# Token blocks of 256 and 320, small first attention passes in batch 0, and a first layer without a loop

**Profile.** One profiled execution on the slowest core, in us unless ns is written; L12 is line 12 of the kernel. 1 busy time (PEld: TensorE's weight loads), 2 busy tenths in 40 slices (PEclk: granted clock), 3 DMA queues, 4 the chain that ended last, 5 costly groups with the idle time before them and its releaser, 6 DMA issues.

```text
span 1076.5 us, 23216 instructions
## 1 busy us (share of the span) xinstructions
PE 1021.1 (95%) x7521; PEld 1002.6 (93%) x7521; DVE 645.0 (60%) x1661; ACT 504.3 (47%) x1220; POOL 581.9 (54%) x597
## 2 busy tenths in 40 slices
PE   3759999999999999999999998999999999999998
PEld 2649999989999989999999998999999999999998
DVE  6857757746676576677477447555554454454554
ACT  6855657545566355575465225333333323232322
POOL 4977767647866576776578347432323323232322
PEclk9999999999999999999999999999999999999999
DMA  7742243322342232332222514010101010101000
GB/s 204 210 144 73 63 112 92 83 65 69 77 118 72 66 91 61 92 100 74 88 70 57 208 60 142 1 45 1 44 0 44 0 44 0 44 0 44 0 22 22
DMA packets 38751, 75.45 MB, mean 70 GB/s; under 512 B 5824, under 2 KB 23168, under 8 KB 38656
## 3 DMA queue, kind: packets, MB, share of 16 engines
q1 hardware_dynamic: 38656, 74.27, 23.9%
HBM read 59.95 MB, written 14.16 MB: 69 GB/s over the span
## 4 chain that ended last, share of the span: by engine, by line
PE 84%; POOL 6%; issue 4%; DVE 3%; ACT 2%; DMA 0%; SPq 0%; ACTq 0%; DVEq 0%; POOLq 0%
PE ps_u L573 37%; PE ps_u L559 33%; PE ps_t L524 5%; PE ps_o L540 4%; PE ps_s L511 3%; POOL prob L894 2%; PE ps_s L513 2%; POOL g_lo L909 1%; ACT prob L637 1%; POOL w_lo L920 1%; POOL k_ex L879 1%; POOL prob L892 0%; DVE g_tmp L778 0%; DMA w_stage<-w 0%; DVE g_tmp L793 0%
## 5 line engine op out<-in xcount | busy, mean ns | idle before, releaser
L909 POOL TENSOR_TENSOR g_lo<-g_tmp,g_hi 128x288 fp32r<-128x288 f32 x256 | 209.8, 826 | 334.9 <-ACT g_hi L661 334.9
L559 PE MATMUL ps_u<-x_hi,w_hi 128*128 128x288 f32 x1024 | 307.9, 301 | 12.3 <-POOL w_lo L920 5.8
L573 PE MATMUL ps_u<-g_hi,w_hi 128*128 128x288 f32 x1024 | 307.6, 300 | 2.3 <-POOL g_lo L909 2.3
L573 PE MATMUL ps_u<-g_hi,w_lo 128*128 128x288 f32 x1024 | 303.6, 296 | 0.0
L559 PE MATMUL ps_u<-x_lo,w_hi 128*128 128x288 f32 x1024 | 302.8, 296 | 0.0
L559 PE MATMUL ps_u<-x_hi,w_lo 128*128 128x288 f32 x1024 | 302.4, 295 | 0.0
L573 PE MATMUL ps_u<-g_lo,w_hi 128*128 128x288 f32 x1024 | 299.9, 293 | 0.0
L559 PEld LDWEIGHTS ps_u<-x_hi,w_hi 128*128 128x128 f32 x1024 | 193.3, 189 | 14.7 <-issue 9.7
L573 PEld LDWEIGHTS ps_u<-g_hi,w_hi 128*128 128x128 f32 x1024 | 193.4, 189 | 3.3 <-POOL g_lo L909 2.5
L573 PEld LDWEIGHTS ps_u<-g_lo,w_hi 128*128 128x128 f32 x1024 | 195.4, 191 | 0.3
L559 PEld LDWEIGHTS ps_u<-x_lo,w_hi 128*128 128x128 f32 x1024 | 193.6, 189 | 0.9
(11 more groups left out here) (59 smaller groups left out, 1539.2 us busy)
## 6 DMA issues: line engine op xcount, KB each, us to landing
qk_raw<-qk SPq DMA_DIRECT2D x128, 192.0 KB, 3.4
w_stage<-w SPq DMA_DIRECT2D x32, 512.0 KB, 4.4
v_raw<-v SPq DMA_DIRECT2D x32, 160.0 KB, 3.0
y_scratch<-y_sum SPq DMA_DIRECT2D x8, 576.0 KB, 3.3
y<-y_sum SPq DMA_DIRECT2D x8, 576.0 KB, 2.9
x_raw<-x_scratch SPq DMA_DIRECT2D x8, 432.0 KB, 3.5
x_raw<-y_scratch SPq DMA_DIRECT2D x8, 432.0 KB, 3.5
v_raw<-v SPq DMA_DIRECT2D x32, 96.0 KB, 3.2
```

The lines of the kernel that those rows point to most:

```text
L559: last = nc.tensor.matmul(ps_u[:, u % 2, 0:BLK], w[:, fc, P * k:P * k + P], x[:, k, :], start=(k == 0 and x is x_hi and w is w_hi), stop=( ...
L573: last = nc.tensor.matmul(ps_u[:, u % 2, 0:BLK], w[:, fc, DM + P * m:DM + P * m + P], x[:, c, :], start=(c == 0 and w is w_hi and x is g_h ...
L909: nc.gpsimd.tensor_tensor(g_lo[:, fc % HALF, :], g_tmp[:, fc % RING, :], g_hi[:, fc % HALF, :].bitcast(F32), ALU.subtract).then_inc(s_glo, 1)
```

**Old kernel.**

| what | before |
|---|---|
| median of 3 executions | 1076.91 us (1076.14 to 1077.58) |
| profiled execution, its own time / span | 1078.35 us / 1076.5 us |
| TensorE busy | 1021.1 us, 95% |
| VectorE / ScalarE / GpSimd busy | 645.0 / 504.3 / 581.9 us |
| TensorE's share of the chain that ended last | 84% |
| TensorE's first layer 1 matmul | at 77.11 us |
| TensorE idle before 100 us / in the whole span | 36.2 / 55.4 us |
| x_raw loads, issue to landing, median | 3.5 us |

**Reference program.**

```python
scores = scale * q @ k.T;  cum = cumsum(log(clip(f, 1e-4, 1)))
attn = softmax(where(causal, -1e9, scores + cum[:, None] - cum[None, :]))
x = (attn @ v)                                    # to (2304, 512)
h = x @ w_in;  x = (max(h, 0) + alpha * min(h, 0)) @ w_out       # layer 1
h = x @ w2_in                                                    # layer 2
g = where(h >= 1, h, where(h <= -1, 0, (h + 1) ** 2 / 4));  out = g @ w2_out
```

**Change tried.** Layer 1's blocks have 256 and 320 tokens by turns; layer 2's stay at 288. In batch 0 the first passes cover queries 0 to 255 (two tiles) and the last ones 256 to 575 (three tiles); the other batches keep 384 and 192. The last tile is rows 448 to 575, whole, not 64 rows. Each weight chunk is loaded straight into a slot of its own, in which its low part is then written (`w_raw` lies on `w_lo`); TensorE waits for each chunk on its own. In the same way `x_raw` lies on `x_lo`, so that a load of x waits until the block before has done its hidden units; the first passes of batch 0 write x into `x_raw` on the chip. GpSimd's normalization uses a two-tensor multiply for all tiles. The loop of layer 1 is written out. The list of steps gets new places.

```diff
-BLK = S // 2
-PASS_TILES = [(0, 1, 2), (3, 4)]
-PASS_Q = [(0, 3 * P), (3 * P, S)]
+SPLIT_X = 2 * P
+BLK = S // 2
+BASE = [min(P * i, S - P) for i in range(QT)]
+SHAPES = [
+    [first_shape(2 * P, (0, 1), (0, P),
+                 [[(0, 0, 0), (1, P, 2 * P)]]),
+     last_shape(2 * P, (2, 3, 4), (0, KEYS[2], KEYS[2] + KEYS[3]),
+                [[(0, 2 * P, 0), (3, 3 * P, S - 2 * P)],
+                 [(4, 4 * P, P // 2), (1, 2 * P, P)],
+                 [(2, 2 * P, 0)]])],
...
 def pass_steps(n):
+    s, h = n // H, n % H
+    if s == 0:
+        time, slot = SET0_LAST - (H - 1 - h) * SET0_EVERY, SET0_EVERY
+    elif s == 1:
+        time, slot = SET1_FIRST + h * SET1_EVERY, SET1_EVERY
+    else:
+        time, slot = PER_BLOCK * (s - 1) + SET_FIRST + h * SET_EVERY, SET_SLOT
...
+    for part, (high, low) in enumerate(X_FIRST):
+        steps += [(high, ("x_high", 1, part)), (low, ("x_low", 1, part))]
+    for c in range(FC):
+        if c < W1_FIRST:
+            time, lag = SET0_LAST - (H - (H * c + H // 2) / W1_FIRST + W1_BEFORE) * SET0_EVERY, W1_LAG * SET0_EVERY
...
+        steps += [(time, ("w_high", c)), (time + lag, ("w_low", c))]
+        steps += [(time - W1_AHEAD, ("load_w1", c))] if c > 0 else []
...
+        def width(T):
+            return (SPLIT_X if T % 2 == 1 else S - SPLIT_X) if isinstance(T, int) and T <= NBLK else BLK
...
             def x_raw_free(T, part):
-                ge(sp, s_xlo[part], T - 1)
+                sp.wait_ge(s_u, UNITS * T - KC)
+                sp.wait_ge(s_xlo[part], T - 1)
...
             def load_w1(c):
-                if c >= STAGE1:
-                    w_low_wait(sp, c - STAGE1)
-                sp.dma_start(w_stage1[:, c % STAGE1, :], w1[c, :, :]).then_inc(s_wst1[c % STAGE1], 16)
+                if c >= W1_SEMS:
+                    sp.wait_ge(s_whi, c - W1_SEMS + 1)
+                sp.dma_start(w_raw[:, c, :], w1[c, :, :]).then_inc(s_w1[c % W1_SEMS], 16)
...
-            w_low_wait(pe, FC - 2)
-            w_low_wait(pe, FC - 1)
-            with pe.Fori(0, B - 1) as b:
-                turn_of_loop(b, 2)
-            turn_of_loop(B - 1, 1)
+            for what in layer1_steps():
...
+                if kind in ("hidden", "out"):
+                    block_step(what[1], (kind, what[2], what[3]), 0 if what[1] == 1 else None)
...
             def x_high(T, part):
-                act.wait_ge(s_x_in[part], 16 * T + 16 * part)
+                if isinstance(T, int) and T == 1:
+                    act.wait_ge(s_join, 2 * k1)
+                else:
+                    act.wait_ge(s_x_in[part], 16 * T - 16)
...
-                        t = prob[0:ROWS[i], buf, OFF[i]:OFF[i] + KEYS[i]]
-                        r = rden[0:ROWS[i], buf, i:i + 1]
-                        if i == PASS_TILES[p][0]:
-                            last = nc.gpsimd.tensor_tensor(t, t, r.to_broadcast([ROWS[i], KEYS[i]]), ALU.mult)
-                        else:
-                            last = nc.gpsimd.tensor_scalar(t, t, r, None, ALU.mult)
+                        t = prob[:, buf, off:off + KEYS[at]]
+                        last = nc.gpsimd.tensor_tensor(t, t, rden[:, buf, at:at + 1].to_broadcast([P, KEYS[at]]), ALU.mult)
```

More of the change, by code:

```diff
@@ L18 @@
+from collections import namedtuple
 from contextlib import ExitStack
@@ L31 @@
 NH = B * H
-NPASS = 2 * H
+SETS = 2 * B
+NPASS = SETS * H
 KC = DM // P
@@ L35 @@
 HALF = FC // 2
-BLK = S // 2
[L37 to L41, removed]
-PASS_TILES = [(0, 1, 2), (3, 4)]
-PASS_Q = [(0, 3 * P), (3 * P, S)]
[L46 to L53, removed]
+KT = (S + P - 1) // P
 SCALE = D ** -0.5
@@ L56, with first_shape, last_shape, shape_of @@
 FMIN, EPS = 1e-4, 1e-9
-X_PARTS = [(0, 3), (3, KC)]
-STAGE1 = 4
+SPLIT_X = 2 * P
+NBLK = 2 * B
+BLK = S // 2
+WIDTH = max(SPLIT_X, S - SPLIT_X, BLK)
+UNITS = 2 * (HALF + KC)
+X_PARTS = [(0, 3), (3, KC)]
+QT = 5
+BASE = [min(P * i, S - P) for i in range(QT)]
+KEYS = [base + P for base in BASE]
+WIDE = BASE[-1]
+Shape = namedtuple("Shape", "tiles off q0 q1 kw first cols q_at k_at groups")
+def first_shape(q, tiles, off, groups):
+    return Shape(tiles, off, 0, q, q, 0, 2 * q, 0, q, groups)
+def last_shape(q, tiles, off, groups):
+    return Shape(tiles, off, q, S, S, q, 2 * S - q, S, 0, groups)
+SHAPES = [
[5 more added lines that the diff above has]
+                 [(2, 2 * P, 0)]])],
+    [first_shape(3 * P, (0, 1, 2), (0, P, 3 * P),
+                 [[(0, 0, 0)],
+                  [(1, P, 0), (2, 2 * P, 2 * P)]]),
+     last_shape(3 * P, (3, 4), (KEYS[2], KEYS[2] + KEYS[3]),
+                [[(0, 3 * P, 0), (1, 3 * P, S - 3 * P)],
+                 [(4, 4 * P, P // 2), (2, 3 * P, P), (3, 3 * P, P + S - 3 * P)]])],
+]
+PAD = KEYS[2] + KEYS[3] + KEYS[4]
+PCOLS = KEYS[2] + KEYS[3] + KT * P
+QW = max(shape.q1 - shape.q0 for pair in SHAPES for shape in pair)
+QK_COLS = max(shape.cols for pair in SHAPES for shape in pair)
+def shape_of(n):
+    return SHAPES[n >= 2 * H][n // H % 2]
+def span_of(shape, g):
+    return min(at for _, _, at in shape.groups[g]), max(at + shape.q1 - q0 for _, q0, at in shape.groups[g])
+def tiles(n):
+    return sum(len(shape_of(k).tiles) for k in range(n))
+def groups(n):
+    return sum(len(shape_of(k).groups) for k in range(n))
+def score_plan():
+    plan, last_use, bank, count = [], [0, 0], 0, 0
+    for n in range(NPASS):
+        plan.append([])
+        for i in shape_of(n).tiles:
+            banks = (0, 1) if KEYS[i] > 512 else (bank,)
+            plan[n].append((banks, max(last_use[k] for k in banks)))
+            count += 1
+            for k in banks:
+                last_use[k] = count
+            bank = 1 - bank if len(banks) == 1 else 0
+    return plan
+SCORE = score_plan()
+W1_SEMS = 8
+W1_FIRST = 16
 STAGE2 = 8
@@ L61 @@
 RING = 4
[L62 to L71, removed]
 PIECES = [
@@ L149 @@
[L149 to L167, removed]
@@ L170, in in_order @@
[L170 to L185, removed]
@@ L211, in refill_steps @@
     return steps + [(None, FC + HALF - 1)] if T == NBLK else steps
[L214 to L221, removed]
+WHEN = [
+    {
+        "load_qk": [-2.6], "load_cum": [-2.5], "load_v": [-1.5],
+        "high": [-1.3], "k_low": [-1.05], "q_low": [-1.05],
+        "score": [-0.8, -0.78], "reduce": [-0.72, -0.62], "exp": [-0.65, -0.5],
+        "v_high": [-0.45], "v_low": [-0.15], "rden": [-0.3], "norm": [-0.25],
+        "turn": [0.0], "evacuate": [0.1], "pt_low": [0.22], "value": [0.35], "fetch": [0.5], "join": [0.6],
+    },
+    {
+        "load_qk": [-3.0], "load_cum": [-2.7], "load_v": [-0.95],
+        "high": [-2.3], "k_low": [-2.0], "q_low": [-2.0],
+        "score": [-1.6, -1.55, -1.15], "reduce": [-1.35, -1.15, -0.85], "exp": [-1.15, -0.95, -0.65],
+        "v_high": [0.1], "v_low": [0.2], "rden": [-0.5], "norm": [-0.4],
+        "turn": [0.0, 0.05, 0.45], "evacuate": [0.15, 0.25, 0.65], "pt_low": [0.25, 0.35, 0.75],
+        "value": [0.5, 0.6, 1.0], "fetch": [1.15], "join": [1.25], "store_x": [1.35],
+    },
+    {
+        "load_qk": [-3.2], "load_cum": [-2.9], "load_v": [-1.3],
+        "high": [-2.4], "k_low": [-2.1], "q_low": [-2.1],
+        "score": [-1.75, -1.7, -1.3], "reduce": [-1.5, -1.4, -1.0], "exp": [-1.3, -1.2, -0.75],
+        "v_high": [-0.2], "v_low": [-0.1], "rden": [-0.55], "norm": [-0.45],
+        "turn": [0.0, 0.05], "evacuate": [0.2, 0.25], "pt_low": [0.35, 0.45], "value": [0.6, 0.7],
+        "fetch": [0.9], "join": [1.05], "store_x": [1.2],
+    },
+    {
+        "load_qk": [-3.0], "load_cum": [-2.7], "load_v": [-1.3],
+        "high": [-2.3], "k_low": [-2.0], "q_low": [-2.0],
+        "score": [-1.6, -1.25], "reduce": [-1.35, -0.95], "exp": [-1.1, -0.7],
+        "v_high": [-0.2], "v_low": [-0.1], "rden": [-0.5], "norm": [-0.4],
+        "turn": [0.05, 0.1], "evacuate": [0.3, 0.35], "pt_low": [0.45, 0.55], "value": [0.7, 0.8],
+        "fetch": [1.0], "join": [1.15], "store_x": [1.3],
+    },
+]
@@ new lines, with pass_steps @@
+LOADS = ("load_qk", "load_cum", "load_v")
+KINDS = set().union(*WHEN)
+PER_BLOCK = len(block_steps())
+SET0_LAST, SET0_EVERY = -1.0, 2.4
+SET1_FIRST, SET1_EVERY = 4.6, 2.7
+SET_FIRST, SET_EVERY, SET_SLOT = -4.0, 3.75, 2.8
+W1_BEFORE, W1_LAG, W1_AHEAD = 0.9, 0.4, 3.5
+W1_LATER, W1_LATER_EVERY, W1_LATER_LAG = 0.5, 1.5, 0.7
+ACTIVATE, G_HIGH, G_LOW, SUM = 1.1, 1.6, 2.2, 0.9
+X_LOAD = (6.8, 2.6)
+X_HIGH, X_LOW = (5.0, 1.0), (4.4, 0.3)
+X_FIRST = ((-1.5, -1.4), (0.5, 0.6))
+Y_STORE = 1.5
+def pass_steps(n):
+    s, h = n // H, n % H
[5 more added lines that the diff above has]
+        time, slot = PER_BLOCK * (s - 1) + SET_FIRST + h * SET_EVERY, SET_SLOT
+    return [(time + at * slot, (kind, n, i))
+            for kind, times in WHEN[s if s < 2 else 2 + s % 2].items() for i, at in enumerate(times)]
@@ L222, in turn_steps, with layer1_steps @@
+def layer1_steps():
+    steps = []
+    for n in range(NPASS):
+        steps += [(time, step) for time, step in pass_steps(n) if n > 1 or step[0] not in LOADS]
```

(260 more changed lines are left out.)

309 lines of the change are left out of this document (132 added, 177 removed).

**Forecast.** TensorE sets the time from block 1 on; ahead of it, loads floor the start near 58 us. 1076.9 - 16 (earlier start) + 8 (moved tile) - 3.3 (stalls) = 1065.6 us; predicted 1065 us, range 1054 to 1078 us.

**After the run.** The kernel now needs 6.2% more time.

The changed kernel took 1142.3 us (median of 4 executions, 1140.76 to 1146.34) against 1076.62 us: a ratio of 1.0615, 95% interval 1.0584 to 1.0645. Its profiled execution took 1141.01 us, with a span of 1139.2 us.

What follows compares the result with a forecast made beforehand.

Steps and rivals of the forecast that it cites:

- The loads need some 50 us at 208 GB/s, so block 1 can start near 61 us: Ahead of block 1: 8.4 MB of weights and smaller q, k, v floor the start near 58 us; 61 us taken.
- Passes without their largest tile are shorter, so the start moves 16 us ahead: Ahead of block 1: eight passes lose their largest tile, about a third of three engines' attention work; start 16 us earlier.
- The two-tensor multiply is cheap, 0.40 us for the first tile against 3.61 us for the two others: GpSimd's normalization ahead of block 1: the two-tensor multiply takes 0.40 us for the first tile, the two others 3.61 us.
- The tile moved into block 1 costs 8 us of TensorE there: 64 instructions at 129 ns: Inside block 1: the third tile's work returns, some eight matmuls or transposes a head, 64 at 129 ns, adding 8 us.
- The written-out loop saves two stalls of TensorE, 3.3 us: Layer 1's loop: writing it out saves the two stalls without a releaser, 3.3 us.
- The way to the other side: At 15 block changes: loading and splitting x sticks out 1.5 us each, 22 us, ending near 1088 us; slower 0.15.

**Why the prediction was wrong.**

The main cause of the measured outcome is a line that the prediction did not weigh: q and k of a head, two copies, come by one transfer whose outer dimension is two, where they came by two transfers of 64 partitions. With two transfers put back alone the changed kernel took 1087.4 us instead of 1142.3, so this line costs 55 of the 66 us. Put alone into the kernel before, it made 1218.5 us of 1077, in one execution. While such a transfer runs alone the DMA moves some 50 GB/s with 0.13 of it busy, about two of 16 engines, and what is issued beside it lands late too: a 144 KB store that is the same in both kernels took 9.9 us instead of 2.0, and 2.6 us with two transfers.

A smaller cause is the order of the steps ahead of block 1: with it changed too, the kernel took 1077.2 us, 10.2 us less.

Step by step, with what the prediction said first:

- *The loads need some 50 us at 208 GB/s, so block 1 can start near 61 us.* This step failed, and it made most of the loss. The rate had been measured with loads shaped otherwise, and was carried over to the changed kernel without looking at the shape of its loads. Measured: 131 GB/s ahead of block 1 (194 before), whose first matmul came at 91.8 us, 14.7 us later than before; and behind it 48 us more (1047.4 against 999.4 us), of which 38.7 us go with two transfers (1008.7 us). The step alone did not set the sign: with two transfers the kernel was still slower than before, by 1%.
- *Passes without their largest tile are shorter, so the start moves 16 us ahead.* This failed on its own as well. The work did shrink: VectorE's until block 1 was 38.0 us and not 56.0, ScalarE's 44.2 and not 58.4, GpSimd's 38.3 and not 53.2. But with two transfers put back, block 1 still started at 76.4 us, only 0.7 us ahead. Work taken away was counted as time, and the order of what is left was not looked at: it puts a head's scores behind the transposes of the head before, and the heads followed one another as a chain of 7.2 us each, with no engine busy over 58%. With a head's loads of q and k, splits, scores, maxima and exponentials placed about half the distance between two heads earlier, and its normalization a quarter, the start was at 65.5 us, 11.6 us ahead, and the kernel took 1077.2 us, level with before (ratio 0.9992 to 1.0011).
- *The two-tensor multiply is cheap, 0.40 us for the first tile against 3.61 us for the two others.* The two rows are not of one size: they have 128 and 640 columns. At the same shape, 128x384, it took 826 ns against 1348 ns, so it is cheaper, by less than the rows suggest.
- *The tile moved into block 1 costs 8 us of TensorE there: 64 instructions at 129 ns.* The sum held: from block 1 on TensorE is busy 988.1 to 989.1 us in the two kernels with two transfers, against 979.5 us, so 8.5 to 9.5 us more, while the feed-forward's matmuls stay at 856 to 857 us in all three. How it is made up did not: net, 41 instructions more stand there, not 64, which makes 0.21 to 0.23 us for each and not 0.129; that the two errors cancel is luck. This price is why an earlier start of 11.6 us brought a span only 1.7 us shorter (11.6 less 9.9 us of longer rest).
- *The written-out loop saves two stalls of TensorE, 3.3 us.* The two waits are gone, but TensorE's idle time from block 1 on is 20.2 to 20.6 us in the two kernels with two transfers and was 19.9 us before. Other waits took the place: 5.2 to 5.5 us for score maxima where it had been 2.6 us, and 2.8 us for the activations of hidden units where it had been 0.3 us. Net, nothing.
- *The way to the other side: x loaded only after the hidden units of the block before.* It did not come about. With one transfer as with two, TensorE waits 0.2 us in all for the low part of x. The kernel became slower by another way, which the prediction did not name.

Of the 48 us that the changed kernel takes more from block 1 on, 26 us are TensorE busy time (1005.6 against 979.5 us), the rest idle. Its granted clock, in shares of full speed, was 0.96 on average from 94 to 180 us, where TensorE was busy 74.8 of 85.9 us, and 0.97 from 180 to 300 us, where it was busy 111.5 of 120 us; with two transfers it is 1.00 on average from block 1 on. How much of the busy time the clock alone makes was not separated.

**What to carry to other kernels.**

Read every rewritten transfer for the size of its outermost dimension before you carry a measured rate over: here, merging two loads into one with a leading two made loads of 2.7 to 3.6 us into one of 11.0 to 16.1 us where the chain shows it, and small transfers beside them landed late. Before you turn work removed from a stretch into time, ask whether the stretch is bound by an engine or by a chain: here no engine was busy over 58% of it, and a new order alone took 10.9 us off. And price work that moves from a stretch that waits into one where TensorE is full: here 8.5 to 9.5 us came back and ate most of an 11.6 us earlier start.

**What the runs showed that I had not expected.**

- A slow transfer slows those issued beside it: loads of 64 KB of v landed after 10.8 us beside the merged loads and after 2.0 us beside the split ones. All of them are issued on SyncE's queue; another queue was not tried.
- The merged load alone cost more in the kernel before than in the changed one: 142 us, in one execution, against 55 us. Why the two differ so much was not tried.
- GpSimd's multiply by a column: as a two-tensor multiply 826 ns for 128x384, as a multiply by a scalar column 1348 ns. It took the normalizations from 174.8 to 136.9 us of GpSimd's time (sums over the five tile sizes; with two loads, where the last tile has 128 rows and not 64).
